# Gate logits carried as eight more value columns of a linear attention, their value products made at the start, and TensorE's frames written out

**Profiler page.** One profiled execution on the slowest core, in us unless ns is written; L12 is line 12 of the kernel. 1 busy time (PEld: TensorE's weight loads), 2 busy tenths in 40 slices (PEclk: granted clock), 3 DMA queues, 4 the chain that ended last, 5 costly groups with the idle time before them and its releaser, 6 DMA issues.

```text
span 568.1 us, 8942 instructions
## 1 busy us (share of the span) xinstructions
PE 493.4 (87%) x3136; PEld 449.3 (79%) x3136; DVE 373.8 (66%) x640; ACT 270.8 (48%) x435; POOL 42.4 (7%) x46
## 2 busy tenths in 40 slices
PE   0439997999999603999999999999999999999996
PEld 0238877887999502999999999889898899889985
DVE  2588798379643331777767777678774877668751
ACT  6997747354222501666665666433433333243312
POOL 2000000000000189000000000000002000020002
PEclk9959999599999555899999999999999999999998
DMA  8960000000000046866676666433324333230001
GB/s 329 420 251 2 1 1 0 1 0 0 1 1 2 0 162 211 286 192 184 194 223 197 199 196 201 129 97 98 112 84 123 100 111 112 84 112 1 0 1 58
DMA packets 22171, 63.58 MB, mean 112 GB/s; under 512 B 2928, under 2 KB 4464, under 8 KB 22128
## 3 DMA queue, kind: packets, MB, share of 16 engines
q1 hardware_dynamic: 20592, 58.27, 31.6%
q0 software_dynamic: 1536, 4.74, 2.2%
HBM read 58.27 MB, written 4.74 MB: 111 GB/s over the span
## 4 chain that ended last, share of the span: by engine, by line
PE 74%; DVE 8%; DMA 5%; issue 4%; POOL 3%; ACT 2%; SPq 2%; DVEq 0%; POOLq 0%; ACTq 0%
PE banks L1129 15%; PE banks L1127 15%; PE banks L1128 15%; PE banks L1137 7%; DMA vv<-v_rows 4%; PE banks L1138 3%; PE banks L1000 3%; PE banks L980 3%; PE banks L999 3%; POOL rows_by_slot L366 3%; PE banks L1010 2%; PE banks L968 2%; PE banks L971 2%; PE banks L1031 1%; PE banks L932 1%
## 5 line engine op out<-in xcount | busy, mean ns | idle before, releaser
L852 DVE TENSOR_TENSOR w_lo<-raw_early,w_hi 128x768 fp32r<-128x768 f32 x84 | 80.0, 957 | 30.7 <-ACT w_hi L527 29.7
L572 ACT ACTIVATE g_hi<-g_all 128x512 fp32r<-128x512 f32 x48 | 30.3, 632 | 118.4 <-DVE g_all L905 118.4
L527 ACT ACTIVATE w_hi<-raw_early 128x768 fp32r<-128x768 f32 x84 | 70.4, 843 | 33.3 <-PE banks L1138 32.8
L1127 PE MATMUL banks<-w_hi,g_hi 128*128 128x384 f32 x192 | 65.1, 339 | 0.5 <-DVE g_lo L907 0.5
L1129 PE MATMUL banks<-w_hi,g_lo 128*128 128x384 f32 x192 | 65.0, 339 | 0.0
L1137 PE MATMUL banks<-h_hi_lo,w_hi 128*128 128x448 f32 x192 | 63.9, 378 | 1.1 <-DVE h_hi_lo L868 1.0
L1128 PE MATMUL banks<-w_lo,g_hi 128*128 128x384 f32 x192 | 64.9, 338 | 0.0
L907 DVE TENSOR_TENSOR g_lo<-g_all,g_hi 128x512 fp32r<-128x512 f32 x48 | 33.3, 693 | 44.2 <-ACT g_hi L572 44.2
L1127 PE MATMUL banks<-ys_hi,w_hi 128*128 128x512 f32 x144 | 56.1, 390 | 1.2 <-DVE ys_lo L882 1.2
L1129 PE MATMUL banks<-ys_hi,w_lo 128*128 128x512 f32 x144 | 57.1, 397 | 0.0
L1128 PE MATMUL banks<-ys_lo,w_hi 128*128 128x512 f32 x144 | 56.8, 394 | 0.0
(11 more groups left out here) (166 smaller groups left out, 1014.4 us busy)
## 6 DMA issues: line engine op xcount, KB each, us to landing
raw_early<-weights SPq DMA_DIRECT2D x84, 384.0 KB, 3.6
raw_late<-weights SPq DMA_DIRECT2D x28, 384.0 KB, 3.1
xq<-q_rows SPq DMA_DIRECT2D x3, 776.0 KB, 16.5
xq<-rows_by_slot SPq DMA_DIRECT2D x12, 194.0 KB, 5.7
kk<-k_rows SPq DMA_DIRECT2D x3, 768.0 KB, 17.9
vv<-v_rows SPq DMA_DIRECT2D x3, 768.0 KB, 19.3
aa<-a_re_rows SPq DMA_DIRECT2D x2, 768.0 KB, 10.5
th<-a_im_rows SPq DMA_DIRECT2D x2, 768.0 KB, 11.8
```

Source lines behind the costliest of these rows:

```text
L527: A(wh[:, slot, :], raw[slot], ACT.Copy).then_inc(w_hi, 1)
L572: A(gh[:, c % GBUF, :], gg[:, c % GBUF, :], ACT.Copy).then_inc(g_hi, 1)
L852: TT(wl[:, slot, :], raw[slot], wh[:, slot, :].bitcast(F32), ALU.subtract).then_inc(w_lo, 1)
L1127: MM(o, lhsT=whi, rhs=mhi, start=first, stop=False)
```

**Starting point.**

| what | value |
|---|---|
| median of 3 runs | 570.04 us (569.46 to 571.6) |
| the profiled execution | 570.21 us, span 568.1 us |
| mean granted TensorE clock | 0.934 of full |
| PE / VectorE / ScalarE busy | 493.4 / 373.8 / 270.8 us |
| share of the chain: PE, DVE, DMA, issue | 74%, 8%, 5%, 4% |
| 160 to 180 us, of 20 us | PE 20.00, DVE 8.71, ACT 6.08 busy |
| 40 to 50 us, of 10 us | PE 10.00, DVE 8.43, ACT 9.52 busy |

**Task.**

```python
for t in range(S):
    new_re = ar * S_re - ai * S_im
    new_im = ar * S_im + ai * S_re
    kv = np.einsum('bhd,bhe->bhde', k[:, :, t], v[:, :, t])
    S_re, S_im = (new_re + kv, new_im)
    y[:, :, t] = np.einsum('bhd,bhde->bhe', q[:, :, t], S_re)
...
x = np.ascontiguousarray(attn_out.transpose(0, 2, 1, 3)).reshape(B * S, H * D)
...
logits = x @ w_gate
expert_idx = np.argmax(logits, axis=1)
...
h = np.maximum(np.einsum('ecd,edf->ecf', disp, w1), 0.0)
y = np.einsum('ecf,efd->ecd', h, w2)
...
h = x @ w_in
g = np.maximum(h, 0.0) + alpha * np.minimum(h, 0.0)
return (g @ w_out).astype(np.float32)
```

**Patch.** The gate logits become eight more columns of every head's values. At the start TensorE multiplies the transposed values, which the host now hands over as a further input (`v_cols`, 2.4 MB), by that head's rows of the gate matrix; VectorE copies the products between the values in SBUF. Each head then carries 56 value columns through scores, state and turn, and VectorE sums the eight extra columns over the heads for each tile. The twelve tiles' transposes, their evacuations and the products with the gate matrix go. The loads are put in another order, the squares of the third part of the decays move from ScalarE after the angles to VectorE ahead of the tangents, the second scaling of frame 0 moves into that frame's first step, and TensorE's three frames are written out without a loop.

```diff
--- before.py
+++ after.py
...
@@ -40,6 +40,9 @@
     D2 = 2 * D
+    V1 = D + E
+    VW = H * V1
+    VT = 2 * B * H // 2 * P
     XW = UW + 4
...
@@ -88,21 +92,20 @@
         alpha = sb("alpha", [P, FB2])
-        wgate = sb("wgate", [P, KB, E])
+        wgate = sb("wgate", [D2, H // 2, 2 * E])
         tok_id = sb("tok_id", [P, NT])
...
         tok_slot = sb("tok_slot", [P, NT], I32)
-        xT = sb("xT", [P, 2, KB * P])
...
         kk = ab("kk", [P, NB * BW])
-        vv = ab("vv", [P, NB * BW])
+        vv = ab("vv_and_logits", [P, NB * B * VW])
         aa = ab("aa", [P, NB * BW])
...
@@ -160,7 +163,9 @@
         CUM, TRQ, TRK, SC, YB, UB = pair[0], bank[2], bank[3], bank[4:6], bank[6], bank[7]
-        XB, LB = bank[0], bank[1]
+        VG = [t.rearrange("p b (j h e) -> p b j h e", j=2, h=H)
+              for t in (pair[3][:, :, 0:2 * H * E], pair[3][:, :, 2 * H * E:4 * H * E], CUM[:, :, UW:UW + 2 * H * E])]
+        vt = early[0:D2, :, :].rearrange("p a c -> p (a c)")
         HB, OB = bank[0:HID], bank[2:6]
@@ -168,13 +173,13 @@
         a_dma = [sem(f"a_dma{n}") for n in range(PARTS)]
-        qkv_dma = [sem(f"qkv_dma{f}") for f in range(NF)]
+        qk_dma = [sem(f"qk_dma{f}") for f in range(NF)]
+        v_dma = [sem(f"v_dma{f}") for f in range(NF)]
         small_dma = sem("small_dma")
-        qkv_here = sem("qkv_here")
         own_ready = sem("own_ready")
...
         im_squared, re_squared, u_ready = sem("im_squared"), sem("re_squared"), sem("u_ready")
-        squared_later = sem("squared_later")
+        squared_later, squared_here = sem("squared_later"), sem("squared_here")
         logs_ready, inv_abs_ready, inv_ready, delta_ready = (
...
@@ -212,12 +217,11 @@
-        Q_FREE = K_FREE = Y_FREE = 1
+        Q_FREE = K_FREE = Y_FREE = L_FREE = 1
         U_FREE = 3
...
         QT_FREE = 4
-        XT_FREE = 2
         USED_FREE = RING
@@ -262,8 +266,9 @@
-        LOGITS_AT = {2: (0, 1), 3: (2, 3), 4: (4, 5), 5: (6, 7), 6: (8,), 8: (9,), 9: (10,), 10: (11,)}
-        assert NT == 12
+        def by_column(ap):
+            return ap.rearrange("p (h x) -> p h x", x=V1)
...
         mask = upto[:, None, :].to_broadcast([P, G4, P])
@@ -276,28 +281,39 @@
-            def load_qkv(f):
+            def load_qk(f):
                 c = slice(f * 2 * BW, (f + 1) * 2 * BW)
                 x = slice(f * 4 * XW, (f + 1) * 4 * XW)
-                sp.dma_start(xq[:, x], q_in[:, x]).then_inc(qkv_dma[f], 16)
-                sp.dma_start(kk[:, c], k_in[:, c]).then_inc(qkv_dma[f], 16)
-                sp.dma_start(vv[:, c], v_in[:, c]).then_inc(qkv_dma[f], 16)
+                sp.dma_start(xq[:, x], q_in[:, x]).then_inc(qk_dma[f], 16)
+                sp.dma_start(kk[:, c], k_in[:, c]).then_inc(qk_dma[f], 16)
...
+            def load_v(f):
+                v = slice(f * 2 * B * VW, (f + 1) * 2 * B * VW)
+                sp.dma_start(vv[:, v], v_in[:, v]).then_inc(v_dma[f], 16)
...
+            def load_vt(f):
+                sp.dma_start(vt[:, f % 2 * VT:(f % 2 + 1) * VT], vt_in[:, f * VT:(f + 1) * VT]
+                             ).then_inc(vt_dma[f], 16)
...
                 load_a(n)
-            load_qkv(0)
-            for f in range(1, NF):
-                if f + 1 < NF:
-                    load_a(f + 2)
-                load_qkv(f)
-            sp.dma_start(wgate[:, :, :], gate_in).then_inc(small_dma, 16)
+            sp.dma_start(wgate[:, :, :], gate_in).then_inc(wg_dma, 16)
+            load_vt(0)
+            load_vt(1)
+            load_v(0)
+            load_v(1)
+            load_qk(0)
+            sp.wait_ge(vg_made, 1)
+            load_vt(2)
+            load_v(2)
+            load_a(3)
+            load_qk(1)
+            load_qk(2)
             sp.dma_start(alpha[:, :], alpha_in).then_inc(small_dma, 16)
+            sp.wait_ge(vg_made, NF)
             for i in range(AHEAD):
...
-            for f in range(NF):
-                sp.wait_ge(qkv_dma[f], 48)
-                sp.sem_inc(qkv_here, 1)
             sp.wait_ge(bases, 1)
@@ -462,12 +478,7 @@
                 act.wait_ge(applied, QT_FREE + 8 * f + (2 * u + 2))
-                A(rows(f, u // 2, u % 2), YB[:, 0:UW], ACT.Copy).then_inc(y_out, 1)
...
-            def xT_evacuate(t):
-                act.wait_ge(xT_made, t + 1)
-                act.wait_ge(logits_made, XT_FREE + t + 1 - 2)
-                A(xT[:, t % 2, :], XB[:, 0:DM], ACT.Copy).then_inc(xT_out, 1)
+                A(heads(rows(f, u // 2, u % 2)), by_column(YB[:, 0:VW])[:, :, 0:D], ACT.Copy).then_inc(y_out, 1)
@@ -481,7 +492,7 @@
                 angle(n)
-            squares(2)
+            table(ACT.Exp)
             exps(0, 0)
@@ -515,8 +526,6 @@
                         hop_sin_cos(f + 1)
-                for t in LOGITS_AT.get(step - 8 * (NF - 1), ()):
-                    xT_evacuate(t)
             act.wait_ge(less_max, 1)
...
@@ -608,12 +618,38 @@
-                dve.wait_ge(squared_later, n - 1)
+                dve.wait_ge(squared_later, n - 2)
                 TT(part(t1, n), part(t1, n), part(lr, n), ALU.add).then_inc(u_ready, 1)
+            def squares_and_sum(n):
...
+                dve.wait_ge(a_dma[n], 32)
+                TT(part(t1, n), part(aa, n), part(aa, n), ALU.mult).then_inc(re_squared, 1)
+                TT(part(lr, n), part(th, n), part(th, n), ALU.mult).then_inc(squared_here, 1)
+                dve.wait_ge(re_squared, n + 1)
+                dve.wait_ge(squared_here, 1)
+                TT(part(t1, n), part(t1, n), part(lr, n), ALU.add).then_inc(u_ready, 1)
...
+            def value_logits(f):
...
+                dve.wait_ge(vg_made, max(f + 1, 2))
+                dve.wait_ge(v_dma[f], 16)
+                for b in range(B):
+                    to = vv[:, f * 2 * B * VW:(f + 1) * 2 * B * VW].rearrange(
+                        "p (j b h x) -> p j b h x", j=2, b=B, h=H)[:, :, b, :, D:V1]
+                    x = dve.tensor_copy(to, VG[f][:, b, :, :, :])
+                x.then_inc(vg_out, 1)
...
+            def tile_logits(f, u):
...
+                dve.wait_ge(y_out, Y_FREE + 4 * f + u + 1)
+                dve.tensor_reduce(logit[:, u % 2 * NB + 2 * f + u // 2, :],
+                                  by_column(YB[:, 0:VW])[:, :, D:V1].rearrange("p h e -> p e h"), AX_X, ALU.add
+                                  ).then_inc(logits_out, 1)
...
             def scale(f, j):
-                dve.wait_ge(qkv_here, f + 1)
+                dve.wait_ge(qk_dma[f], 32)
                 dve.wait_ge(exp_ready, 2 * f + (j + 1))
@@ -700,28 +736,32 @@
-                c = slice((u % 2) * UW, (u % 2 + 1) * UW)
+                c = slice((u % 2) * VW, (u % 2 + 1) * VW)
                 src, dst = (w0, w1) if u < 2 else (w1, w2)
                 dve.wait_ge(added, ROT_FREE + 8 * f + (2 * u + 2))
-                TT(dst[:, c], UB[0:D2, 0:UW], src[:, c], ALU.add).then_inc(state_out, 1)
+                TT(dst[:, c], UB[0:D2, 0:VW], src[:, c], ALU.add).then_inc(state_out, 1)
...
-                c, h = slice(b * UW, (b + 1) * UW), slice(b * H, (b + 1) * H)
+                c, h = slice(b * VW, (b + 1) * VW), slice(b * H, (b + 1) * H)
                 def bc(i):
-                    return hop[:, i, h][:, :, None].to_broadcast([D2, H, D])
+                    return hop[:, i, h][:, :, None].to_broadcast([D2, H, V1])
...
                 dve.wait_ge(turned, 2 * f + (b + 1))
-                TT(heads(wtmp[:, :]), heads(UB[0:D2, 0:UW]), bc(5), ALU.mult)
-                TT(heads(w0[:, c]), heads(w2[:, c]), bc(4), ALU.mult).then_inc(shift_steps, 1)
+                TT(by_column(wtmp[:, :]), by_column(UB[0:D2, 0:VW]), bc(5), ALU.mult)
+                TT(by_column(w0[:, c]), by_column(w2[:, c]), bc(4), ALU.mult).then_inc(shift_steps, 1)
                 dve.wait_ge(shift_steps, 2 * f + (b + 1))
...
                 for s in range(2, 10):
+                    if s == 2 and f >= 1:
+                        tile_logits(f - 1, 3)
+                    if s in (4, 6, 8):
+                        tile_logits(f, s // 2 - 2)
                     if s == 4 and nxt is not None:
@@ -746,6 +786,8 @@
                         continue
+                    if s == 2 and f == 0:
+                        scale(0, 1)
                     if s == 2:
@@ -768,17 +810,18 @@
                 squared_abs(n)
+            squares_and_sum(2)
             for n in range(2):
...
                 correct_log(part(lr, n), part(t1, n), n)
-            squared_sum(2)
+            value_logits(0)
+            value_logits(1)
             phase(0, 0)
...
             phase(0, 1)
-            scale(0, 1)
@@ -787,6 +830,7 @@
             first_q_evacuate(1)
+            value_logits(2)
             mask_scores(0, 0)
@@ -800,13 +844,12 @@
-            dve.wait_ge(logits_made, XT_FREE + NT)
-            dve.tensor_copy(logit[:, :, :].rearrange("p t e -> p (t e)"), LB[:, 0:NT * E]).then_inc(logits_out, 1)
+            tile_logits(NF - 1, 3)
...
-            dve.wait_ge(logits_out, 1)
```

(101 more changed lines are left out.)

**Predicted.** The prediction took TensorE to bound the last frame: 9.7 us of tile work, 3.4 us behind it and 3 us at the start, minus 2 us for VectorE, gave 14 us less, about 556 us, between 550 and 562.5.

**Outcome.** Change in run time: +2.6%.

The changed kernel took 584.34 us (median of 4 runs, 582.79 to 584.87), against 569.75 us (564.54 to 571.6) of the kernel before. The ratio is 1.0255, with a 95% interval from 1.0198 to 1.0311. It is slower by about 14.6 us, where 14 us less had been forecast. The profiled execution took 584.87 us, with a span of 582.9 us against 568.1.

The account below looks back on a forecast made before the run.

Parts of the forecast that it names:

- VectorE's new work in the frames: Middle of frames 0 and 1: longer state adds, twelve sums and copies of the value products, 2 us more.
- The start, forecast 3 us earlier: Start: exponentials, phases, sines and first transposes some 3 us earlier, if the values land by about 22 us.
- the squares leave ScalarE: Start: ScalarE loses two squares of 1.47 us, part of the some 3 us gained there.
- whether the loads would land in time: Start: the 3 us gain holds if the values, now queued ahead of the queries, land by about 22 us.
- The scaling moved off the start: Start: VectorE's scaling of 0.95 us and its twin for the keys leave the path to the first rotation.
- The last frame: Last frame, 160 to 180 us: TensorE bounds it, so work that leaves TensorE there comes off the end.
- 9.7 of tile work: Ahead of the last apply: eleven tiles' transposes at 0.36 us and ten tiles' products at 0.57 us go, 9.7 us.
- 3.4 behind the last product: Behind the last apply: the 4.2 us chain becomes a 0.49 us evacuation and a some 0.3 us sum, 3.4 us less.
- twelve tiles at 0.93 us: TensorE's cost per tile: 0.57 us of products with the gate matrix and 0.36 us of transposes, 0.93 us together.
- The eight more columns: TensorE: they should cost little, since groups with 48 columns go at the weight-load pace of those with 128.

**Why the prediction was wrong.**

**The step that failed.** The prediction gave VectorE's new work in the frames 2 us: longer state adds, twelve small sums, and the copies of the value products. As work that was about right: VectorE's busy time between the first transposes and the third group of frame 2 rose by 4.7 us, of which 1.9 us is a scaling moved there from the start, and a sum takes 0.22 us. What it left out is that each sum has to wait for ScalarE's evacuation of the attention's output, and that VectorE takes its work in order, so everything behind the sum waits too. ScalarE in turn takes the queries' evacuation of the same step first, and that one waits for TensorE's next transposes, although the output had been finished before them. After the change VectorE stood still for 30.4 us in front of those sums, 18.5 of them in frames 0 and 1 and up to the third group of frame 2, and the frames that were to take 2 us more took 17.5 us more. At the first sum it stood still for 4.83 us, and the time from the fifth group's transposes to the sixth's was 8.4 us instead of 6.8. In step 6 of frame 0 its copy of the keys, which stands behind a sum, began 1.18 us after the transposes that it needs, where before the change it began 0.04 us after them. The Trainium skill says in "TensorE: Matmul & The Clock Gate", section "Architectural detail: the array is 16× 32×32, not 1× 128×128", that ScalarE and VectorE are "strict FIFO"; these 1.18 us agree with it.

**The main cause of the measured outcome is this wait.** It is shown from both sides. With ScalarE's two evacuations exchanged and nothing else, the changed kernel took 571.51 us, a ratio of 0.9987 to the kernel before (0.9932 to 1.0042) where it had been 1.0255; VectorE's wait fell to 10.6 us. With the sums and their waits added to the kernel before, and their result unused, the kernel took 583.09 us against 572.03; the interval of that ratio, 0.9994 to 1.0239, is wide, but the trace has the third group of frame 2 13.3 us later, with 31.5 us of the same wait. The wait is not the whole miss: against the forecast of 556 us the time was 28 us too long, and with the exchange it was still some 15 us too long. The start below is the next largest part.

**How waits of about a microsecond become 9 us and more.** The windows between the first transposes and the third group of frame 2, and from there to the first scatter, show it. First the changed kernel (us, then busy time of TensorE, its weight loads, VectorE, ScalarE, GpSimd; the granted clock; DMA share, GB/s):

```profile
43.70:173.80 130.10, 113.43 (x737) 96.05 (x738) 91.03 (x182) 68.30 (x97) 0.00 (x0) 0.85 0.04 16
173.80:213.90 40.10, 34.39 (x273) 33.45 (x271) 21.97 (x66) 11.57 (x19) 2.09 (x3) 0.84 0.01 1
```

then the kernel before:

```profile
36.30:148.90 112.60, 104.64 (x737) 90.15 (x738) 86.30 (x171) 66.65 (x95) 0.00 (x0) 0.91 0.01 4
148.90:198.30 49.40, 44.80 (x381) 44.07 (x379) 20.93 (x62) 17.54 (x31) 2.06 (x2) 0.88 0.00 1
```

and the changed kernel with the output evacuated first:

```profile
43.50:164.50 121.00, 111.55 (x737) 96.19 (x738) 90.83 (x182) 68.86 (x98) 0.00 (x0) 0.85 0.04 16
164.50:199.90 35.40, 30.57 (x273) 30.05 (x271) 22.16 (x66) 11.37 (x18) 2.05 (x2) 0.93 0.01 1
```

In frames 0 and 1 TensorE executes 737 records before and after. It was idle for 8.0 us (112.6 less 104.6), then for 16.7, and with the exchange for 9.5: of the 9.1 us that the exchange saves there, 7.2 are idle time. The other 8.8 us that the change added to the frames are as many records, the value products among them a little wider, at a lower clock, 0.85 against 0.91. In the last frame the exchange saved 4.7 us more, 3.8 of them busy time, at a granted clock of 0.93 instead of 0.84. With the sums alone added to the kernel before, the frames took 13.0 us more, 4.8 of them idle and 8.2 busy at 0.85. So the wait cost twice: as idle time, and as half clock after it. How it divides is less firm than the total, since each trace is one execution. In the kernel before with nothing but TensorE's frames written out, the two windows differ from the original's by 0.3 us and not at all in clock; but the kernel before ranged over 13 us in thirteen runs (563.29 to 576.97), at mean granted clocks from 0.950 to 0.924.

**The start, forecast 3 us earlier, was 7.4 us later.** The prediction saw the squares leave ScalarE and asked only whether the loads would land in time. It gave the value products no time on TensorE and named no reason. The trace before showed half speed for the kernel's first products: the first four records of the sums took 2.90 us where the last four took 1.45, and the first transposes 1.06 us for four records where later ones took 0.6. Now sixty-four records at 0.22 us each lay ahead of the sums that ScalarE waits for, and those sums began at 29.29 us instead of 19.46. With a quarter of the products, and the output evacuated first, the first transposes came at 35.2 instead of 43.6 us. Against the 36.3 us of before, the squares and the scaling moved away were then worth about 1 us, not 3. The squares brought nothing: on VectorE they now stand ahead of the tangents, so that the logarithms were ready at 21.7 us in that kernel, where it was 20.2 before, and VectorE's first phase, which waits for TensorE's sums, began at 27.31 us instead of 26.68. What is left is the scaling.

**The scaling moved off the start came back as a wait.** The prediction counted its two operations as gone from the path to the first rotation. They now stand in frame 0's first step on VectorE (lines 654 and 655 below), ahead of the logarithms for frame 1 (line 670). The timeline of the changed kernel:

```profile
54.15 0.95 DVE L654 TENSOR_TENSOR xq<-xq,aa 128x768 f32<-128x768 f32 x1
55.02 0.95 DVE L655 TENSOR_TENSOR kk<-kk,t 128x768 f32<-128x768 f32 x1
...
59.03 1.75 DVE L670 TENSOR_TENSOR lr<-lr,t 128x1536 f32<-128x1536 f32 x1
...
60.87 1.11 PE L992 MATMUL banks<-lr,ones 128*96 128x384 f32 x2 [1.57 <-issue]
61.77 1.49 PE L993 MATMUL banks<-lr,ones 128*96 128x384 f32 x2
```

TensorE's totals start right when the logarithms are done, after 1.57 us of idle time that the kernel before did not have, and then fall to half clock. That step takes 10.2 us from one group's transposes to the next instead of 7.0. This is read from the trace; no run put the scaling back alone.

**The last frame was right in kind.** Forecast were 13.1 us (9.7 of tile work and 3.4 behind the last product). Measured were 9.4 us from frame 2's third group to the scatter, and 14.0 with the exchange (35.4 against 49.4 us). The 9.4 are the same gain less the wait and the clock. The chain behind the last evacuation shrank by 3.5 us, as forecast. That 14.0 lies so near 13.1 is partly luck: TensorE's busy time fell by 14.2 us, where twelve tiles at 0.93 us make 11.2 (an estimate from the rows of before) and the rest is the higher clock, 0.93 against 0.88; its idle time did not fall at all (4.6 and 4.8 us), so new waits took the place of the shorter chain.

**What was not the cause.** Writing out TensorE's frames alone left the time where it was: 570.16 us against 572.03. The eight more columns cost little: at full clock two records of a head's products took 0.22 us before and after.

**The sum with what was measured**, at the spans' scale: 7.4 us at the start, 17.5 in frames 0 and 1, 9.4 off in the last, and 0.7 off behind it, 14.8 us more. With the wait cut from 30.4 to 10.6 us there are 7.2 at the start, 8.4 in the frames, 14.0 off, and 1.6 off behind it: no gain. The remaining 8.4 us of the frames are 1.5 us of idle time and 6.9 us of busy time at a lower clock; the step with the moved scaling takes 3.2 us more than before in that kernel too (55.06 to 65.28 us), and for the rest no single cause was isolated.

**What to carry to other kernels.**

A small operation put into an engine's program costs the wait in front of it, not its duration: ask which other engine's program its input comes from, and what stands ahead of it there. When a new consumer appears for an evacuation that nobody was in a hurry for, move that evacuation up at the same time; here two calls exchanged were worth about 15 us, by the two ratios. And before filling an engine's idle time at the start, ask at what speed it runs there and what stands behind it; time idle on one engine can still be the lead of another.

**What the runs showed of the hardware that was not expected.**

- TensorE's clock did not rise during the value products at the start, and did not hold during those between two steps. Sixty-four records in one unbroken stretch of 13.81 us ran at 0.22 us each, the pace of 1.2 GHz (the thirty-two from 36.88 us on took 0.11 us each), and the sums of 384 columns that followed took half their time only from 34.3 us on. With only one frame's products left at the start and thirty-two records between two steps of frame 0, the granted clock fell from 1.00 to 0.50 during them and stayed there for over 13 us, with TensorE busy 1.00 of every 1.00 us. The Trainium skill says in "TensorE: Matmul & The Clock Gate", section "What's actually happening", that activity releases the throttle; here 13.81 us without a gap did not.
- The recorded clock is not to be trusted at the start: the window from 10 to 40 us of the changed kernel gives 1.00, while the products there go at half pace. The durations tell the level.
- Idle times that differ little had very different prices: after 1.19 us ahead of the totals of the angles (the kernel with the output evacuated first) TensorE went on at full clock, after 1.95 us at the same place (the changed kernel) at half. In the changed kernel an idle time of 1.55 us at 157.6 us was followed by half clock from about 160.3 to 177 us, with TensorE busy throughout.
